# Attention of two heads on halves of the TensorE array, with the row sums taken in the exponentials

### Which function is being tuned?

```python
scores = scale * np.matmul(q, k.transpose(0, 1, 3, 2))
mask_local = (rel >= 0) & (rel < stride)                       # stride = 32
mask_strided = (rel >= 0) & (pos[None, :] % stride == pos[:, None] % stride)
scores = np.where(masks[None, :, :, :], scores, -1000000000.0)
scores = scores - np.max(scores, axis=-1, keepdims=True)
attn = np.exp(scores)
attn = attn / (np.sum(attn, axis=-1, keepdims=True) + 1e-09)
x = np.matmul(attn, v)             # then laid out as tokens x 512
xn = x / np.sqrt(np.mean(x * x, axis=-1, keepdims=True) + 1e-06) * rms_g
g = xn @ w_gate                                                # 512 x 1536
y = (g / (1 + np.exp(-g)) * (xn @ w_val)) @ w_out
out = np.maximum(y @ w_in, 0.0) ** 2 @ w_out2                  # 512 x 2048
```

### What was edited?

k is stored once, with its two heads on row halves 0 to 63 and 64 to 127, and each head's scores are a matmul on 64 rows of the array, heads alternating and writing two PSUM banks. The maximum, times minus the scale, becomes the bias of the exponential, which reads PSUM block by block and sums the rows as it goes; GpSimd multiplies the probabilities by the inverse sums before they are turned. VectorE takes over the copy of the turned probabilities from ScalarE. v is the stationary side of the value matmul, so that its result comes out turned, one head in each column half of the array, and the output transposes are left out. The stages' lags become 1, 3 and 4 steps, probabilities have four buffers, and the memsets of the padding are left out.

```diff
--- before.py
+++ after.py
-        self.blocks = [(n, h) for n in range(len(self.tiles)) for h in range(2)]
+        self.blocks = [(h, n) for h in range(2) for n in range(len(self.tiles))]
...
-LAG_T, LAG_PV, LAG_X = 2, 3, 4
+LAG_N, LAG_T, LAG_PV = 1, 3, 4
...
-        k_sb = sb("k_sb", [P, 2, 2, S], stack=att)
+        k_sb = sb("k_sb", [P, 2, S], stack=att)
...
-        scores_ps, probsT_ps, o_ps = (banks[4], banks[2]), (banks[5], banks[1]), (banks[6], banks[0])
+        scores_ps, probsT_ps = (pairs[1], pairs[0]), (banks[6], banks[1])
...
-                sp.dma_start(k_sb[0:D, slot, 0, :], kT[w, 0:D, :]).then_inc(k_in[slot], 16)
-                sp.dma_start(k_sb[D:P, slot, 1, :], kT[w, D:P, :]).then_inc(k_in[slot], 16)
+                sp.dma_start(k_sb[:, slot, :], kT[w]).then_inc(k_in[slot], 16)
...
+            def normalise(n, s):
+
+                g = GROUP[s]
+                p = probs[0:g.nq, s % 4, 0:g.nb * g.nk].rearrange("p (b k) -> p b k", k=g.nk)
+                pool.wait_ge(inv_done, n + 1)
+                nc.gpsimd.tensor_tensor(p, p, rowinv[0:g.nq, s % 2, 0:g.nb].unsqueeze(2).to_broadcast([g.nq, g.nb, g.nk]),
+                                        ALU.mult).then_inc(probs_done, 1)
...
+                if (s >= LAG_N or not start) and not (drain and s >= LAG_N):
+                    normalise(GROUPS * batch + s - LAG_N, (s - LAG_N) % GROUPS)
...
-                    pe.wait_ge(shifted, n + 1 - ring)
-                ps = scores_ps[s % ring]
+                    pe.wait_ge(exp_done, n + 1 - ring)
+                ps, nt = scores_ps[s % ring], len(g.tiles)
                 if not g.local:
-                    mask = mask_sb[0:g.nq, MASK_S:MASK_S + g.nb * SQ].rearrange("p (b k) -> p b k", k=SQ)[:, :, 0:g.nk]
+                    mask = mask_sb[0:g.nq, MASK_S:MASK_S + nt * SQ].rearrange("p (b k) -> p b k", k=SQ)[:, :, 0:g.nk]
                 elif g.i == 0:
-                    mask = mask_sb[0:g.nq, MASK_L:MASK_L + 4 * P].rearrange("p (b k) -> p b k", k=P)
+                    mask = mask_sb[0:g.nq, MASK_L + P:MASK_L + 3 * P].rearrange("p (b k) -> p b k", k=P)
                 else:
-                    mask = mask_sb[0:g.nq, MASK_L + 2 * P:MASK_L + 6 * P].rearrange("p (b k) -> p b k", k=P)
-                nc.tensor.matmul(ps[0:g.nq, 0:g.nb * g.nk], idb[0:g.nq, 0:g.nq], mask, start=True, stop=False,
-                                 skip_group_check=True)
-                for t in range(len(g.tiles)):
-                    last = nc.tensor.matmul(ps[0:g.nq, 2 * t * g.nk:2 * (t + 1) * g.nk].rearrange("p (h k) -> p h k", k=g.nk),
-                                            q_sb[:, g.slot, g.q0[t]:g.q0[t] + g.nq],
-                                            k_sb[:, g.slot, :, g.k0[t]:g.k0[t] + g.nk],
-                                            start=False, stop=True, skip_group_check=True)
+                    mask = mask_sb[0:g.nq, MASK_L + 2 * P:MASK_L + 4 * P].rearrange("p (b k) -> p b k", k=P)
+                for h in range(2):
+                    nc.tensor.matmul(ps[0:g.nq, h, 0:nt * g.nk], idb[0:g.nq, 0:g.nq], mask, start=True, stop=False,
+                                     skip_group_check=True)
+                for t in range(nt):
+                    for h in range(2):
+                        rows = slice(h * D, (h + 1) * D)
+                        last = nc.tensor.matmul(ps[0:g.nq, h, t * g.nk:(t + 1) * g.nk],
+                                                q_sb[rows, g.slot, g.q0[t]:g.q0[t] + g.nq],
+                                                k_sb[rows, g.slot, g.k0[t]:g.k0[t] + g.nk],
+                                                start=False, stop=True, skip_group_check=True)
...
             def times_values(n, s, warm, arrivals):
                 g = GROUP[s]
                 pe.wait_ge(v_in[g.slot], 16 * arrivals)
                 pe.wait_ge(probsT_copied, n + 1)
                 if warm:
-                    pe.wait_ge(o_normed, n + 1 - ring)
-                for m, (t, h) in enumerate(g.blocks):
-                    v0 = (g.tiles[t] * 2 + h) * VW
-                    last = nc.tensor.matmul(o_ps[s % ring][0:g.nq, m * VW:(m + 1) * VW],
-                                            probsT[0:g.nk, s % 2, m * g.nq:(m + 1) * g.nq],
-                                            v_sb[0:g.nk, g.slot, v0:v0 + VW], start=True, stop=True)
-                last.then_inc(o_done, 1)
-
-            def turn_outputs(n, s, warm):
-                g = GROUP[s]
-                pe.wait_ge(o_normed, n + 1)
-                if warm:
                     pe.wait_ge(xT_stored, n)
                 for t in range(len(g.tiles)):
-                    last = nc.tensor.transpose(xT_ps[:, t * g.nq:(t + 1) * g.nq],
-                                               o_sb[0:g.nq, s % 2, t * P:(t + 1) * P], idf[0:g.nq, 0:g.nq])
+                    for h in range(2):
+                        m, v0 = g.blocks.index((h, t)), (g.tiles[t] * 2 + h) * VW
+                        last = nc.tensor.matmul(xT_ps[h * D:(h + 1) * D, t * g.nq:(t + 1) * g.nq],
+                                                v_sb[0:g.nk, g.slot, v0:v0 + D],
+                                                probsT[0:g.nk, s % 2, m * g.nq:(m + 1) * g.nq], start=True, stop=True)
...
-            def exponentials(n, s):
+            def exponentials(n, s, warm, ring):
                 g = GROUP[s]
-                act.wait_ge(shifted, n + 1)
-                p = probs[0:g.nq, s % 2, 0:g.nb * g.nk]
-                nc.scalar.activation(p, p, ACT.Exp, scale=SCALE).then_inc(probs_done, 1)
+                act.wait_ge(bias_done, n + 1)
+                if warm:
+                    act.wait_ge(sum_read, n - 1)
+                    act.wait_ge(probsT_done, n - 3)
+                for m, (h, t) in enumerate(g.blocks):
+                    last = nc.scalar.activation(probs[0:g.nq, s % 4, m * g.nk:(m + 1) * g.nk],
+                                                scores_ps[s % ring][0:g.nq, h, t * g.nk:(t + 1) * g.nk], ACT.Exp,
+                                                bias=minus_max[0:g.nq, s % 2, m:m + 1], scale=SCALE,
+                                                accum_out=rowsum[0:g.nq, s % 2, m:m + 1])
+                last.then_inc(exp_done, 1)
...
-            def shift(n, s, warm, ring):
+            def row_maxima(n, s, warm, ring):
 
                 g = GROUP[s]
-                ps = scores_ps[s % ring][0:g.nq, 0:g.nb * g.nk].rearrange("p (b k) -> p b k", k=g.nk)
-                top = rowmax[0:g.nq, s % 2, 0:g.nb]
+                nt = len(g.tiles)
+                if not isinstance(n, int) or n:
+                    dve.wait_ge(bias_done, n)
+                if warm:
+                    dve.wait_ge(exp_done, n - 1)
                 dve.wait_ge(scores_done, n + 1)
-                nc.vector.tensor_reduce(top, ps, AX.X, ALU.max).then_inc(max_done, 1)
+                ps = scores_ps[s % ring][0:g.nq, :, 0:nt * g.nk].rearrange("p h (b k) -> p h b k", k=g.nk)
+                nc.vector.tensor_reduce(rowmax[0:g.nq, 0:g.nb].rearrange("p (h b) -> p h b", h=2), ps,
+                                        AX.X, ALU.max).then_inc(max_done, 1)
                 dve.wait_ge(max_done, n + 1)
+                nc.vector.tensor_scalar(minus_max[0:g.nq, s % 2, 0:g.nb], rowmax[0:g.nq, 0:g.nb], -SCALE, None,
+                                        ALU.mult).then_inc(bias_done, 1)
+
+            def invert_sums(n, s, warm):
+                g = GROUP[s]
+                dve.wait_ge(exp_done, n + 1)
+                if not isinstance(n, int) or n:
+                    dve.wait_ge(inv_done, n)
                 if warm:
-                    dve.wait_ge(probsT_done, n - 1)
-                nc.vector.tensor_tensor(probs[0:g.nq, s % 2, 0:g.nb * g.nk].rearrange("p (b k) -> p b k", k=g.nk),
-                                        ps, top.unsqueeze(2).to_broadcast([g.nq, g.nb, g.nk]),
-                                        ALU.subtract).then_inc(shifted, 1)
-
-            def divide_by_sum(n, s, warm, ring):
+                    dve.wait_ge(probs_done, n - 1)
+                nc.vector.tensor_scalar(rowsum_eps[0:g.nq, 0:g.nb], rowsum[0:g.nq, s % 2, 0:g.nb], 1e-9, None,
+                                        ALU.add).then_inc(sum_read, 1)
+                dve.wait_ge(sum_read, n + 1)
+                nc.vector.reciprocal(rowinv[0:g.nq, s % 2, 0:g.nb], rowsum_eps[0:g.nq, 0:g.nb]).then_inc(inv_done, 1)
+
+            def copy_probsT(n, s, warm, ring):
                 g = GROUP[s]
-                o = o_ps[s % ring][0:g.nq, 0:g.nb * VW].rearrange("p (b v) -> p b v", v=VW)
-                dve.wait_ge(o_done, n + 1)
-                nc.vector.tensor_scalar(rowsum[0:g.nq, 0:g.nb], o[:, :, D], 1e-9, None, ALU.add).then_inc(sum_read, 1)
-                dve.wait_ge(sum_read, n + 1)
-                if not isinstance(n, int) or n:
-                    dve.wait_ge(o_normed, n)
```

(57 more changed lines are left out.)

32 lines of the change are left out of this document (6 added, 26 removed).

### Where does the old version spend its time?

The page is one execution under the profiler, slowest core; times in us unless marked ns, Lnnn a source line. Parts: engine busy times, 40 slices in busy tenths (PEclk is TensorE's granted clock), DMA queues, the critical chain, the costliest instruction groups (busy, mean ns, idle before and its releaser), DMA issues.

```text
span 991.2 us, 15325 instructions
## 1 busy us (share of the span) xinstructions
PE 965.8 (97%) x4984; PEld 808.3 (82%) x4984; DVE 568.2 (57%) x1040; ACT 346.9 (35%) x642; POOL 297.0 (30%) x222
## 2 busy tenths in 40 slices
PE   7989999999999999899999999999999999999998
PEld 5868878878888888688888888888888888888886
DVE  6865557756567555768555555545454545444444
ACT  4743344434345333344222342323222222323221
POOL 2544344634436555356333341010102020202000
PEclk9999999999999999999999999999999999999999
DMA  7613323242332223222222220010101010100013
GB/s 215 194 50 104 113 66 101 100 119 83 110 116 87 78 83 96 96 74 64 64 63 63 74 86 0 1 42 1 42 0 42 0 42 0 42 0 1 0 67 124
DMA packets 35641, 67.10 MB, mean 68 GB/s; under 512 B 3984, under 2 KB 4880, under 8 KB 35600
## 3 DMA queue, kind: packets, MB, share of 16 engines
q1 hardware_dynamic: 35168, 66.17, 21.4%
q10 hardware_dynamic: 432, 0.43, 0.2%
HBM read 61.86 MB, written 4.72 MB: 67 GB/s over the span
## 4 chain that ended last, share of the span: by engine, by line
PE 84%; DVE 4%; DMA 3%; issue 3%; POOL 2%; ACT 2%; SPq 1%; DVEq 0%; ACTq 0%; POOLq 0%
PE bank L541 75%; PE bank L456 3%; PE bank L480 3%; DMA raw_w<-weights 2%; POOL w_lo L336 2%; PE bank L468 1%; DVE acc L1010 1%; ACT w_hi L773 1%; PE bank L453 1%; PE bank L491 1%; DVE hid L990 1%; DVE acc L930 1%; DMA k_sb<-kT 1%; ACT h_hi L768 0%; PE bank L510 0%
## 5 line engine op out<-in xcount | busy, mean ns | idle before, releaser
L336 POOL TENSOR_TENSOR w_lo<-raw_w,w_hi 128x512 fp32r<-128x512 f32 x176 | 234.6, 1358 | 566.7 <-ACT w_hi L773 566.7
L541 PE MATMUL bank<-x_hi,w_hi 128*128 (+2 forms) x800 | 299.7, 375 | 1.6 <-POOL x_lo L364 1.6
L541 PE MATMUL bank<-x_hi,w_lo 128*128 (+2 forms) x800 | 295.9, 370 | 0.0
L541 PE MATMUL bank<-x_lo,w_hi 128*128 (+2 forms) x800 | 295.8, 370 | 0.0
L541 PE MATMUL bank<-h_hi,w_hi 128*128 128x512 f32 (+1 forms) x560 | 209.0, 373 | 7.0 <-DVE acc L1010 4.8
L541 PE MATMUL bank<-h_lo,w_hi 128*128 128x512 f32 (+1 forms) x560 | 207.9, 371 | 0.0
L541 PE MATMUL bank<-h_hi,w_lo 128*128 128x512 f32 (+1 forms) x560 | 207.8, 371 | 0.0
L1010 DVE TENSOR_TENSOR acc<-bank,acc 128x512 f32 (+2 forms) x360 | 207.4, 628 | 0.7 <-PE bank L541 0.7
L763 ACT ACTIVATE act_sb<-bank 128x512 f32<-128x512 f32 (+1 forms) x140 | 77.2, 551 | 289.7 <-PE bank L541 289.5
L541 PEld LDWEIGHTS bank<-x_hi,w_hi 128*128 128x128 f32 x800 | 150.8, 189 | 27.2 <-issue 1.8
L541 PEld LDWEIGHTS bank<-x_hi,w_lo 128*128 128x128 f32 x800 | 150.6, 188 | 27.2
(11 more groups left out here) (52 smaller groups left out, 546.0 us busy)
## 6 DMA issues: line engine op xcount, KB each, us to landing
raw_w<-weights SPq DMA_DIRECT2D x176, 256.0 KB, 2.9
q_sb<-qT SPq DMA_DIRECT2D x16, 288.0 KB, 3.2
k_sb<-kT SPq DMA_DIRECT2D x32, 144.0 KB, 3.9
out<-acc SPq DMA_DIRECT2D x4, 1024.0 KB, 4.5
v_sb<-v_local SPq DMA_DIRECT2D x8, 390.0 KB, 4.8
v_sb<-v_strided SPq DMA_DIRECT2D x8, 325.0 KB, 4.1
out<-acc SPq DMA_DIRECT2D x2, 256.0 KB, 3.1
mask_sb<-consts_bf ACTq DMA_DIRECT2D x1, 224.0 KB, 4.2
```

What stands on the lines that cost most here:

```text
L336: nc.gpsimd.tensor_tensor(lo, raw_w[:, i, :], hi.bitcast(F32), ALU.subtract).then_inc(w_split[i], 1)
L541: mm = nc.tensor.matmul(ps[:, 0:width], w[:, col:col + P], x, start=(first and p == 0), stop=(last and p == 2), skip_group_check=True)
```

### What were the times without the change?

| | |
|---|---|
| median of runs | 991.14 us |
| profiled execution, span | 991.2 us |
| PE busy | 965.8 us (97%) |
| PE weight loads busy | 808.3 us (82%) |
| DVE busy | 568.2 us (57%) |
| ACT busy | 346.9 us (35%) |
| POOL busy | 297.0 us (30%) |
| chain that ended last | PE 84%, DVE 4%, DMA 3%, issue 3%, POOL 2%, ACT 2% |

### What was predicted before the run?

TensorE was taken to bound the kernel where attention runs beside the matrix products. Overlapping value passes, an unchanged prologue and a little lost on the way gave 11 us less: 980 us, range 966 to 992.

### Did it help?

Slower: a run takes 4.1% more time than it did.

The changed kernel took 1031.93 us (median of 4 runs, 1027.99 to 1032.55), the kernel before 991.87 us in the same comparison: a ratio of 1.0406, 95% interval 1.0384 to 1.0427. It is 40 us slower, where 11 us less was forecast.

The account below looks back on a forecast made before the run.

Parts of the forecast that it names:

- The saving on TensorE: Attention beside the chunks: 0.12 us less per group in series, 0.52 with overlap; 3 to 13 us over 26 groups.
- The scores: Attention per group: eight passes of 126 columns, again 0.85 us in series, hardly less overlapped if stationary tiles load at 0.109.
- The value matmuls: Attention per group: from 0.87 us to 0.85 one after the other, about 0.45 if the column halves overlap.
- the output transposes: Attention per group on TensorE: 0.14 us leaves the path.
- The mask: Attention per group on TensorE: the second mask matmul adds about 0.04 us.
- First step that failed: Prologue: gains little; ScalarE stays below 30 us, POOL's scaling adds 13 to 16.22, making 29 of 30 us.
- I count between 3 us gained and 5 lost: Prologue: net effect when POOL takes away what TensorE saves there.
- Second step that failed: Beside the chunks: TensorE bounds the kernel, with 2.21 us of attention per group and no idle time.
- Third: POOL's scaling of the probabilities: about 1.02 us per group, 13 us in all, counted in the prologue only.
- The strongest way to the other side: Nothing overlaps and a late POOL costs 0.5 us in each of 22 prologue groups: 999 us; slower had chance 0.12.

### Why was the prediction wrong?

The chunks are the pieces of the feed-forward part, 36 products each, beside which 26 of the 48 attention groups run; the prologue is the stretch ahead of the first product, with the other 22.

**What it said.** TensorE bounds the attention beside the chunks and would save 3 to 13 us there; in the prologue POOL would take away what TensorE saves, between 3 us gained and 5 lost; 980 us in all, where 1031.9 us was measured against 991.9.

**The main cause.** The loss is in two halves, and in neither does TensorE have more of its own work. The prologue ends 18.8 us later (first product at 78.8 us instead of 60.0). TensorE stands there at 1.2 GHz for 66.6 us instead of 3.1, and the new chain over VectorE, ScalarE and POOL is about as long as the slowed TensorE; with the scores on full rows, the maximum left out and the probabilities scaled on VectorE the first product starts at 62.6 us. Beside the chunks 21.7 us are lost. The load of v now stands waiting ahead of the weights in SyncE's queue, and moving it one step later took the kernel from 1031.93 to 1017.69 us. And POOL scales the probabilities, which cost 6 to 12 us there against doing it on VectorE.

**The saving on TensorE: right in kind, and in size partly by luck.** Added up over all of the attention beside the chunks, with time at 1.2 GHz counted half, the kernel before spends 59.8 us and the changed one 53.9: 5.9 us saved. The two halves of the array do work side by side. But the terms were off and made up for each other. The scores were to take hardly less and gave 5.0 us (19.2 to 14.2; 0.64 us instead of 0.85 for a large group). The value matmuls were to come down to 0.45 us a group and take 0.58, which gave 4.3 us (18.7 to 14.4), and the output transposes 3.3. The mask was to cost 0.04 us a group and costs 0.09, 2.3 us in all, and 4.3 us went into the transposes of the probabilities (9.1 to 13.4), which the sum had as unchanged: pauses at each change of kind were left out. The Trainium skill, page "TensorEngine Tiling (Array Packing)", section "Key Properties", says that a change of tiling mode drains TensorE. The trace agrees, with pauses of mostly 0.22 to 0.36 us at 1.2 GHz. With all matmuls on the whole array the kernel took 1029.75 us against 1031.93, but that version also has 7.4 us more of attention on TensorE beside the chunks, so it bounds the pauses and does not measure them.

**First step that failed: the prologue as a matter of engine rates.** "I count between 3 us gained and 5 lost" came from busy times at the full clock. Four things were measured in its place, one taken out after the other, by the start of the first product in one execution each (executions of one and the same prologue differed by 2 to 4 us):
- With the v load moved alone (nothing changed in the prologue) it starts at 79.3 us; with the maximum left out, so that one exponential replaces four with sums and a bias, at 77.2: 2.1 us, no more than the spread. The slow TensorE hides the chain: at the full clock the same step is 5.7 us (74.1 to 68.4).
- With full rows for the prologue's scores as well, at 68.4 us: 8.8 us are the clock's. Score matmuls on 64 rows kept TensorE at 1.2 GHz for 61.7 us of the prologue, full rows for 13.9.
- With the probabilities scaled on VectorE instead of POOL, at 62.6 us: 5.8 us. In POOL's in-order queue the scaling and the squares hold each other up; TensorE waited 2.6 us for squares in one place.
- 2.6 us are left to the kernel before (60.0 us). They were not taken apart.

The order matters. With the whole chain in place, the full clock alone brought 1.0 us in one execution (to 77.8, with 22.3 us at 1.2 GHz) and 5 in another (79.3 to 74.1 us), and with both kinds of matmul on the whole array the prologue still ended at 75.8 us. Of the chain, making the bias on ScalarE instead of VectorE and dropping the addition of 1e-9 gave 3.5 us (74.1 to 70.6), not clear of the spread; both VectorE operations had lasted up to 1.3 us beside POOL instead of 0.17, 19 of the 43 in that prologue over 0.3 us.

**Second step that failed: beside the chunks only TensorE's own work was counted.** The change puts the value matmul four steps behind the scores instead of three, and the load of the next v waits for it. That wait used to be met when SyncE came to it (no wait from 60 to 400 us); now it is met at the end of TensorE's step (eight waits, 11.5 us in all), and the weights are asked for behind it. With that load moved one step later the kernel took 1017.69 us instead of 1031.93: 14.2 us. The same wait put into the kernel before, by one number, cost it 6 to 7 us (999.35 us). The forecast looked at the lag as a latency of attention and not at who stands behind the wait in a queue.

**Third: what the scaling on POOL costs beside the chunks was put at nothing.** The forecast had POOL's own time only, and only in the prologue. Moving it to VectorE took 10.2, 12.3 and 6.4 us off the time behind the first product in three pairs of kernels (943.0 to 932.8, 936.0 to 923.8 and 932.0 to 925.6 us), and 8.5, 17.1 and 5.5 us off the whole kernels. How POOL's scaling costs this stays open. It is not VectorE's scalings of x, which are stretched beside POOL (6.81 us for four) but still take 6.11 us when POOL has no probabilities to scale. POOL's in-order queue is the likely way: the low parts of the weights start 0.88 us after the high parts without the scaling and 1.69 with it. No version tested that alone.

**What the parts make together.** Without the maximum, with full rows in the prologue, the later v load and the scaling on VectorE the kernel takes 990.01 us, the kernel before 990.92 in that comparison. The stretch behind the first product is then 2.8 us shorter than before (923.8 against 926.6) and the prologue 2.6 longer. With the maximum kept it is 1001.84 us. The saving on TensorE is there, and 5.9 us lies nearer to the lower end of the 3 to 13 that were forecast.

**The strongest way to the other side, 999 us,** had POOL in the prologue right and was too small: it knew nothing of the clock and of SyncE's queue.

### What carries over to other kernels?

Packing two small matmuls into halves of the array can save passes and still lose: look at what the array does while nothing else fills it, by the length of one kind of matmul at two places, since passes on half of the array's rows kept the clock at 1.2 GHz here. Before reading a difference of a few us out of one trace, look how far two traces of the same code lie apart; here it was 2 to 5 us. When a stage is moved a step later, go through every wait on its semaphore, and through what stands behind that wait in the same queue. Two limits of about the same size hide each other, so take them out together before calling one of them innocent.

### What was not expected of the hardware?

- With score matmuls on 64 rows and TensorE busy 30.00 of 30 us, the clock stayed at 1.2 GHz until 45.6 us and was there for 61.7 us of the prologue; with the same work on 128 zero-padded rows it rose at 9.8 us and was there for 13.9. Column halves mattered less: full columns alone still left 53.7 us at 1.2 GHz, where the unchanged prologue had 63.5 to 72.0.
- The same prologue had its first rise of the clock at 33.6, 37.7, 46.9 and 76.9 us in four executions, and its end moved by only 2.1 us.
- The clock column of the profile showed 1.00 for a stretch at 1.2 GHz, because the first record of the clock came at 46.9 us. The length of the same matmuls, 1.14 us there and 0.64 at 364 us, did not mislead.
- Four exponentials with sums show eight instructions: each is followed by a read of the accumulator of 0.19 to 0.22 us, and one of 128 columns takes 0.34 us from start to start, so that four take 1.4 us where the one of 512 took 0.63.
- VectorE's four-element operations took up to 1.71 us instead of 0.17 beside POOL, and four 576-wide scalings 6.81 us instead of 3.0. The kernel before shows the other side: its scalings kept their 0.81 us each, and POOL's operation beside them took 3.55 us instead of about 1.3.
